# Placing the 24 one-hot slot tiles of a routing round: two runs of 16 and 8, or six groups of four

### Which function is being tuned?

```python
def _moe_ref(x, w_gate, w1, w2):
    ...
    order = np.argsort(-flat)                 # flat = (x @ w_gate).flatten()
    for idx in order:
        tok, e = (int(idx) // E, int(idx) % E)
        if assigned[tok] >= 0 or counts[e] >= cap:
            continue
        assigned[tok] = e
        counts[e] += 1
    ...
    for e in range(E):
        mask = assigned == e
        h = np.maximum(x[mask] @ w1[e], 0.0)
        out[mask] = h @ w2[e]

def _moe2_ref(x, w_in, w_out):
    h = x @ w_in
    r = np.maximum(h, 0.0)
    g = r * r
    return (g @ w_out)
```

### What does the change do?

The list of duties gets five duties "group of slots" in place of the one "rest of slots", and `one_hot` takes the number of a group of four tiles. Answer 17 forms group 0. The semaphores are raised after the same tiles as before, the 16th and the 24th. By the sorted list, the order on VectorE around it goes from

answer 17 with 16 tiles, square of block 6, 8 tiles, square of block 7, answer 18, square of block 8

to

answer 17 with 4 tiles, square of block 6, groups 1 to 4 (16 tiles), square of block 7, group 5 (4 tiles), answer 18, square of block 8.

Groups 3 and 4 have a place of their own in the list, behind the duty of the block `down2(4)`, but that block has no work for VectorE. In the first search, which runs before the rounds, all 24 tiles follow each other in either kernel.

```diff
+    GROUP = 4
...
-    DUTIES += [(DONE_AT - 9.1, "rest of slots", 0), (DONE_AT + 3.1, "next round", 0), (DONE_AT + 9.1, "first count", 0)]
+    DUTIES += [(DONE_AT + 3.1, "next round", 0), (DONE_AT + 9.1, "first count", 0)]
+    mine_at_unit = (DONE_AT - 13 - 4) // 3
+    DUTIES += [(3 * (mine_at_unit + 1 + n // 2) + 4.1 + n / 10, "group of slots", 1 + n) for n in range(NT // GROUP - 1)]
...
-            def one_hot(part):
+            def one_hot(group):
-                tiles = (slice(0, FIRST), slice(FIRST, NT))[part]
-                for c in range(tiles.start, tiles.stop):
+                tiles = range(group * GROUP, (group + 1) * GROUP)
+                for c in tiles:
                     last = V.tensor_scalar(hot[:, c], slot_no[:], slot[:, c:c + 1], None, ALU.is_equal)
-                last.then_inc((s_part, s_dve)[part], 1)
+                if tiles.stop == FIRST:
+                    last.then_inc(s_part, 1)
+                elif tiles.stop == NT:
+                    last.then_inc(s_dve, 1)
...
-                    elif duty == "rest of slots":
-                        one_hot(1)
+                    elif duty == "group of slots":
+                        one_hot(n)
...
                 if h == HANDS - 2:
-                    one_hot(1)
+                    for group in range(1, NT // GROUP):
+                        one_hot(group)
```

### What does the profiler show before the change?

The page is one execution under the profiler, slowest core; times in us unless marked ns, Lnnn a source line. Parts: engine busy times, 40 slices in busy tenths (PEclk is TensorE's granted clock), DMA queues, the critical chain, the costliest instruction groups (busy, mean ns, idle before and its releaser), DMA issues.

```text
span 866.2 us, 19406 instructions
## 1 busy us (share of the span) xinstructions
PE 833.0 (96%) x7103; PEld 778.0 (90%) x7103; DVE 556.1 (64%) x1286; ACT 321.1 (37%) x654; POOL 264.3 (31%) x267
## 2 busy tenths in 40 slices
PE   7999998898999999999999999999999999999995
PEld 6888885478999999999999999999999999999995
DVE  8899975677685568656865686578657742642210
ACT  3455455541326132513351335124412442262332
POOL 6755430020135023502440243024302531251233
PEclk7999999999999999999999999999999999999998
DMA  6777736050023002300230023002201220230000
GB/s 174 217 223 225 199 121 237 2 174 1 2 73 120 9 0 81 119 0 0 82 118 0 3 90 107 0 19 93 88 0 47 77 75 1 74 101 28 1 1 27
DMA packets 28302, 65.18 MB, mean 75 GB/s; under 512 B 5216, under 2 KB 11360, under 8 KB 28256
## 3 DMA queue, kind: packets, MB, share of 16 engines
q1 hardware_dynamic: 25184, 55.12, 20.3%
q0 software_dynamic: 3072, 9.44, 3.5%
HBM read 55.10 MB, written 9.44 MB: 75 GB/s over the span
## 4 chain that ended last, share of the span: by engine, by line
PE 84%; DVE 10%; issue 2%; ACT 1%; DMA 1%; POOL 1%; SPq 0%; DVEq 0%; ACTq 0%
PE bank L1090 15%; PE bank L1091 14%; PE bank L1092 14%; PE bank L1176 7%; PE bank L1178 7%; PE bank L1177 7%; PE bank L1052 4%; DVE hot L882 4%; PE bank L1198 2%; PE bank L992 2%; PE bank L1010 2%; PE bank L1030 2%; PE bank L975 1%; PE bank L968 1%; PE bank L998 1%
## 5 line engine op out<-in xcount | busy, mean ns | idle before, releaser
L502 POOL TENSOR_TENSOR h_lo<-sq_h,h_hi 128x384 fp32r<-128x384 f32 x128 | 140.6, 1098 | 441.3 <-ACT h_hi L633 441.3
L912 DVE SCALAR_TENSOR_TENSOR sq_h<-bank,relu_h 128x384 f32<-128x384 f32 x128 | 71.2, 556 | 117.4 <-ACT relu_h L628 111.5
L1090 PE MATMUL bank<-x_hi,wi_hi 128*128 128x384 f32 x384 | 132.0, 344 | 0.4 <-DVE x_lo L906 0.4
L633 ACT CAST h_hi<-sq_h 128x384 fp32r<-128x384 f32 x128 | 65.7, 513 | 179.1 <-DVE sq_h L912 177.2
L1176 PE MATMUL bank<-wo_hi,h_hi 128*128 128x384 f32 x384 | 131.1, 341 | 0.0
L1177 PE MATMUL bank<-wo_lo,h_hi 128*128 128x384 f32 x384 | 128.7, 335 | 0.0
L1091 PE MATMUL bank<-x_lo,wi_hi 128*128 128x384 f32 x384 | 128.7, 335 | 0.0
L1092 PE MATMUL bank<-x_hi,wi_lo 128*128 128x384 f32 x384 | 128.6, 335 | 0.0
L1178 PE MATMUL bank<-wo_hi,h_lo 128*128 128x384 f32 x384 | 128.6, 335 | 0.0
L620 ACT ACTIVATE h_hi<-bank 128x384 fp32r<-128x384 f32 x64 | 31.3, 492 | 156.2 <-PE bank L1092 156.2
L628 ACT ACTIVATE relu_h<-bank 128x384 f32<-128x384 f32 x128 | 62.6, 489 | 67.3 <-PE bank L1092 66.1
(11 more groups left out here) (179 smaller groups left out, 1603.3 us busy)
## 6 DMA issues: line engine op xcount, KB each, us to landing
raw<-in_w SPq DMA_DIRECT2D x48, 512.0 KB, 4.2
a_sb<-in_alpha SPq DMA_DIRECT2D x48, 96.8 KB, 2.7
k_sb<-in_k SPq DMA_DIRECT2D x48, 96.0 KB, 2.5
q_sb<-in_q SPq DMA_DIRECT2D x48, 96.0 KB, 2.5
v_sb<-in_v SPq DMA_DIRECT2D x24, 192.0 KB, 3.0
x_rows<-x_row SPq DMA_DIRECT2D x24, 192.0 KB, 2.8
staged<-in_w_out SPq DMA_DIRECT2D x6, 512.0 KB, 9.5
raw<-in_w_in SPq DMA_DIRECT2D x3, 512.0 KB, 6.9
```

The lines of the kernel that those rows point to most:

```text
L502: gp.tensor_tensor(h_lo[:, (FB1 + m) % NB, :], sq_h[:, m % 2, :], h_hi[:, (FB1 + m) % NB, :].bitcast(fp32), ALU.subtract).then_inc(s_sqlo, 1)
L633: sc.copy(h_hi[:, (FB1 + m) % NB, :], sq_h[:, m % 2, :]).then_inc(s_sqhi, 1)
L912: V.scalar_tensor_tensor(sq_h[:, m % 2, :], h_ps[(DB + FB1 + m) % NB][:, 0:CAP], 0.0, relu_h[:, m % 2, :], ALU.max, ALU.mult).then_inc(s_f ...
L1090: T.matmul(ps, w_hi, m_hi_, start=start, stop=False)
```

### What were the times without the change?

| | |
|---|---|
| median of 3 runs | 868.98 us (868.86 to 870.74) |
| the profiled execution's own time | 867.98 us |
| its span in the profile | 866.2 us |
| mean granted TensorE clock | 0.987 of full speed |
| busy share of TensorE (PE) | 96% |
| busy share of VectorE (DVE) | 64% |
| busy share of ScalarE (ACT) | 37% |
| busy share of GpSimd (POOL) | 31% |

### Did it help?

Run time went up by 0.87%.

The changed kernel took 874.18 us (median of five runs, 873.63 to 879.6) against 868.98 us before; the ratio is 1.0087 with a 95% interval of 1.0065 to 1.0108, so it is slower, by more than the spread of the runs. Two of the five runs lie near 879.5 us, the profiled one among them (879.52 us, span 877.8 us): its trace lost about 5 us ahead of the first tile that the change moves, a late start that traces of other kernels here show too.

A forecast was written before the change was run, and what follows sets the result against it. TensorE was taken to bound the rounds, waiting for VectorE's 24th tile; seven rounds each about 0.5 us longer gave 7 x 0.5 = 3.5 us, so 872.5 us was predicted, with a range of 870.0 to 876.0 us.

The forecast's parts named there:

- TensorE's wait for the 24th tile: Before the matmuls at L1055, which need all 24 hot tiles: wait of 0.91 us predicted to become about 1.4 us.
- the second square's move in front of the last four tiles: On VectorE, the second square's 0.47 to 0.55 us enters the path, so the last tile comes about 0.5 us later.
- the first square's earlier place: On VectorE, first square moves forward by 12 tiles, to near 329.8 from 331.74; no TensorE wait seen, so nothing gained.
- 7 x 0.5 = 3.5 us: About 0.5 us longer TensorE wait in each of the seven rounds that search for the next, 3.5 us in all.
- GpSimd's subtraction: A 1.06 us subtraction running over the eight tiles; predicted to fall into the run of 16, costing the same 0.8 us.
- The forecast reason for the opposite outcome: Subtraction, begun earlier, no longer holds tiles up: each round gains 0.3 us, time 867; faster by over 0.2% had chance 0.07.

### Why the prediction had the direction right and the size too small

**What was right.** The forecast was that TensorE's wait for the 24th tile is what counts, that the second square's move in front of the last four tiles delays that tile by about half a microsecond, and that the first square's earlier place gives nothing back. The traces show each of these: 5.23 us from the first tile to the end of the 24th became 5.71 us, TensorE's wait of about 0.9 us became 1.35 to 1.38 us in six rounds, and 0.46 us became 0.94 us in the seventh, and no other wait of TensorE changed in the rounds. The waits there grew from 5.9 to 9.2 us, so the forecast term for the waits, "7 x 0.5 = 3.5 us", measured 3.3 us. That GpSimd's subtraction would cost the tiles the same 0.8 us in its new place held too, 3.40 us for a run that took 2.60 us undisturbed. The forecast reason for the opposite outcome, that the subtraction would no longer hold the tiles up, did not come about. That the measured median lies inside the stated range of 870.0 to 876.0 us is in part luck: the sum had no term for the clock, and the range was wide enough to hold what the clock added.

The Trainium skill, "SBUF — State Buffer", section "Who interferes with whom", says that a VectorE instruction in a two-port mode and a GpSimd instruction shut each other out of a shared port pair for a whole instruction; the trace agrees in so far as a tile, 0.25 us in the median, took up to 1.05 us where the subtraction of 1.08 us ran. That the tiles are formed in such a mode is shown by no run here.

**The main cause, shown.** The square in the path to the 24th tile makes TensorE's wait 0.48 us longer in each of seven rounds. With only that square put back behind the last tile, and the early first square and the groups kept, the kernel took 868.91 us in the median of twelve runs, 1.0001 of the kernel before, and the wait was 0.90 us again. An earlier eight runs of it gave 873.07 us, five of them with the late start that is told below, but in both traces the way from the first wait to the seventh took what it took before the change (503.8 and 503.7 us, against 503.8 us). With the old order and three spare tiles in the square's stead the wait was 1.4 us and that way took 506.6 us; the median was 875.19 us.

**The step that failed.** The sum stopped at the waits: "7 x 0.5 = 3.5 us", 872.5 us, with no term for what TensorE does after a longer wait, and so put that at nothing without a reason. The measured median is 5.2 us over before, and the ratio of 1.0087 corresponds to 7.6 us. What was missing is TensorE's clock: behind two of the seven longer waits, in both traces of the changed kernel, the granted clock fell to about half (0.52 for 3.4 us, the 1.2 GHz level), after TensorE had stood idle for about 1.4 us and had then done 24 matmuls of six columns in 0.76 us. That costs 1.5 us each time, 3.0 us in each trace: a round takes 87.1 us with it, 85.6 us without. Behind the seven waits of 0.9 us or less in the trace of before there was none, nor in either trace of the kernel with the square put back. With the longer wait filled by six matmuls whose outcome nobody reads, its trace had no such stretch, every full round took 85.6 us, and the time was 871.84 us, 3.3 us over before, which is the forecast size. How many such stretches the untraced runs had is not known; the median's 5.2 us less the 3.3 us of the waits leave room for about one.

The Trainium skill, "TensorE: Matmul & The Clock Gate", section "HAM oscillation — how this bites in real kernels", tells of a kernel whose TensorE waits for a DMA after each block of matmuls, so that its clock falls and the next block starts slowly. Those waits are longer than the ones here; the traces agree that the clock can fall behind a wait, with the 0.52 above, and show it behind one of about 1.4 us for VectorE. They also show that it is no certainty: two of the seven waits in each of two traces, and none of seven in the trace of the kernel with three spare tiles. What decides which wait is followed by it was not found.

What raises the ratio beyond the median is that two of the five runs of the changed kernel lie near 879.5 us; the one of them that was traced lost about 5 us in its late start, ahead of the first tile that the change moves, and that is no effect of the waits. Judged by their times, such starts fell on five of eight runs of the kernel with the square put back on one chip and on one or two of 12 on another, and on two of 22 and two or three of 17 of the kernel before. Whether the change makes them likelier was not settled.

### What carries over to other kernels?

Where one engine waits for the last of a series, count only what stands between the start of the series and its last member on the engine that makes it: cutting the series into pieces changed nothing here, but the square that slipped in ahead of the last piece was paid in full. Duties sorted by a place in a list can fall together where a place has no work of its own, so read the resulting order, not the places. And a wait of TensorE cost more than its length where the clock behind it fell: price the idle time and then look at the granted clock in the stretch after it.

### What did the runs show of the hardware?

Behind a wait of TensorE that was 0.48 us longer its clock did not always stay up: it never fell after 21 waits of 0.9 us or less in three traces, and it fell four times after 14 waits in the two traces of the changed kernel, each time after one of about 1.4 us, though not after the seven equally long ones in the trace with three spare tiles.

The start of the program varies more than expected. In the profiled run after, VectorE waited 2.51 us for a load near 18 us where it had waited 0.55 us before; the granted clock was 0.69 against 0.97 between 24 and 40 us, though 0.78 against 0.50 between 12 and 24 us, and the first search's 24 matmuls came 3.5 us later. Which of these made the start late was not tested; the kernel with three spare tiles waited 2.48 us for that load too, with a granted clock of 1.00 up to 40 us, and its 24 matmuls came only 1.3 us later than before. The kernel with the square put back shows how this misleads: 873.07 us in one set of eight runs and 868.91 us in the next of twelve, with 503.8 and 503.7 us between the first and the last wait in the two traces.
